# More first-product pairs issued as 512-column matmuls in a seven-product block multiplication

### What is the reference?

```python
x = attention(q, k, v, proj)                    # masked by hash buckets, gives 1536 x 512
h = x @ moe_w_in                                # 512 x 2048
g = np.where(h > 0, h, np.exp(np.minimum(h, 0)) - 1)
x = g @ moe_w_out                               # 2048 x 512
h = x @ moe2_w_in
g = s * np.maximum(h, 0) ** 2 + b
out = g @ moe2_w_out
```

### What was edited?

Which products are wide depends on the step. Steps 0 to 2 and step 8 keep narrow products. Steps 3 to 5 have two wide ones (indices 0, 4), and steps 6 and 7 have four (0, 1, 4, 5). From step 9 on, a step that follows a sum of x blocks on VectorE has four (0, 1, 4, 5), which is 16 steps, and the other 23 have six (0, 1, 3, 4, 5, 6). Bank sums for indices 5 and 6 get a second addition where they are wide (C12, C21), and the first ones are now called C12_HALF and C21_HALF. ScalarE's activation of the first half of the gate (L1192, f = 0) waits for C12 and no longer for C11. The number of wide products goes from 156 to 216. The new argument of `load_w` is not used by any call.

```diff
...
@@ -72,12 +73,13 @@
 W_PIECES = 4
 
-WIDE, WIDE_FROM = (0, 1, 3, 4), STEPS + 1
-
-P1_ALL, U2_HALF, U2, U4, U3_HALF, U3, C11_HALF, C12, C11, C22, C21 = range(1, 12)
-ALL_SUMS = range(1, 12)
-SUMS = len(ALL_SUMS)
+
+WIDE_MORE, WIDE_LESS = (0, 1, 3, 4, 5, 6), (0, 1, 4, 5)
+
+P1_ALL, U2_HALF, U2, U4, U3_HALF, U3, C11_HALF, C12_HALF, C11, C12, C22, C21_HALF, C21 = ALL_SUMS = range(1, 14)
+
+SECOND = {0: P1_ALL, 1: U2, 3: U3, 4: C11, 5: C12, 6: C21}
 
 BIT_PAIR = 2 * BITS
@@ -117,18 +119,38 @@
     return None
 
+@lru_cache(None)
 def wide(step):
-    return step >= WIDE_FROM
-
-def summed(step, n):
-
-    seconds = (P1_ALL, U2, U3, C11)
-    done = SUMS * step - len(seconds) * min(step, WIDE_FROM)
-    if wide(step):
-        return done + n
-
-    return done + n - sum(second <= n for second in seconds)
+
+    if step < 3 or step == STEPS:
+        return ()
+    if step < STEPS:
+        return WIDE_LESS if step > 5 else (0, 4)
+    return WIDE_LESS if x_by_vector(step - 1) else WIDE_MORE
+
+def x_step(step):
+
+    q, p = step // STEPS, step % STEPS
+    first = 0 if q else 1
+    return (T1, T3, T2, T4)[p - first] if q + 1 < 2 * CHUNKS and first <= p < first + 4 else None
+
+def x_by_vector(step):
+    return x_step(step) is not None
+
+@lru_cache(None)
+def summed(step, n=None):
+
+    if n is None:
+        return summed(step - 1, C21) if step else 0
+    return summed(step) + sum(m <= n for m in ALL_SUMS if is_sum(step, m))
+
+def is_sum(step, n):
+    return n not in SECOND.values() or any(SECOND[k] == n for k in wide(step))
 
 def operands(place, later):
...
@@ -918,7 +940,7 @@
                         pe.wait_ge(g_ready, 2 * step - 1)
                     elif n == 3 and step > 1:
                         pe.wait_ge(g_ready, 2 * step)
-                    if n == 4 and wide(step):
+                    if n == 4 and 0 in wide(step):
                         pe.wait_ge(added, summed(step, P1_ALL))
                     elif n == 4:
                         pe.wait_ge(p1_kept, step + 1)
@@ -936,7 +958,7 @@
                             pe.wait_ge(xb_split, 7 * (q - 1) + X_SPLIT[b])
                     w, x = [[t[m % 2][:, j] for t in pair] for pair, m, j in
                             (((wi_hi, wi_lo), step, a), ((xb_hi, xb_lo), q, b))]
-                    if n in WIDE and wide(step):
+                    if n in wide(step):
                         both = [xb[q % 2][:, :, b, k * Q:(k + 1) * Q] for k in range(DK)]
                         halves_of = h_ps[bank][:].rearrange("p (w n) -> p w n", w=2)
                         mm(halves_of, w[0][:, 0:P], both[0], start=True, stop=False)
@@ -1174,7 +1196,7 @@
                 layer, q, p = step // LAYER, step // STEPS, step % STEPS
                 act.wait_ge(product_done, NP * step + 1)
                 if step > 1:
-                    act.wait_ge(added, summed(step - 2, C11))
+                    act.wait_ge(added, summed(step - 2, C12))
                 copy(p1_sb[step % 2][:], h_ps[0][:, 0:Q]).then_inc(p1_kept, 1)
                 if step + 1 < 2 * LAYER:
                     if step:
@@ -1187,7 +1209,7 @@
                     if step == 1 and f == 1:
 
                         round_sums(step + 1)
-                    act.wait_ge(added, summed(step, C21 if f else C11))
+                    act.wait_ge(added, summed(step, C21 if f else C12))
                     wait(act, e_done, 2 * step - 1 + f)
                     nc.scalar.activation(r_sb[f][:], h_sb[f][:], ACT.Relu, scale=1.0 if layer else -1.0).then_inc(r_done, 1)
                     act.wait_ge(r_done, 2 * step + f + 1)
@@ -1391,7 +1413,7 @@
                 p1, u2, u4, u3 = [t[step % 2][:] for t in (p1_sb, u2_sb, u4_sb, u3_sb)]
                 first, other = slice(0, Q), slice(Q, CHUNK)
                 for n in part:
-                    if n in (P1_ALL, U2, U3, C11) and not wide(step):
+                    if not is_sum(step, n):
 
                         continue
                     if n == P1_ALL:
@@ -1399,12 +1421,11 @@
                         last = tt(p1, rest[0], p1, ALU.add)
                     elif n == U2_HALF:
                         dve.wait_ge(product_done, NP * step + 2)
-                        if wide(step):
+                        if 0 in wide(step):
                             dve.wait_ge(added, summed(step, P1_ALL))
                         else:
                             dve.wait_ge(p1_kept, step + 1)
-                            if step:
-                                dve.wait_ge(added, summed(step - 1, C21))
+                            wait(dve, added, summed(step))
                         last = tt(u2, bank[1], p1, ALU.add)
                     elif n == U2:
                         dve.wait_ge(added, summed(step, U2_HALF))
@@ -1423,19 +1444,25 @@
                         dve.wait_ge(product_done, NP * step + 5)
                         wait(dve, g_made, 2 * step)
                         last = tt(h_sb[0][:, first], bank[0], p1, ALU.add)
-                    elif n == C12:
+                    elif n == C12_HALF:
                         dve.wait_ge(product_done, NP * step + 6)
                         dve.wait_ge(added, summed(step, U4))
                         last = tt(h_sb[0][:, other], bank[1], u4, ALU.add)
+                    elif n == C12:
+                        dve.wait_ge(added, summed(step, C12_HALF))
+                        last = tt(h_sb[0][:, other], rest[1], h_sb[0][:, other], ALU.add)
                     elif n == C11:
                         dve.wait_ge(added, summed(step, C11_HALF))
                         last = tt(h_sb[0][:, first], rest[0], h_sb[0][:, first], ALU.add)
                     elif n == C22:
                         dve.wait_ge(added, summed(step, U3))
                         last = tt(h_sb[1][:, other], bank[2], u3, ALU.add)
-                    else:
+                    elif n == C21_HALF:
                         dve.wait_ge(product_done, NP * step + 7)
                         last = tt(h_sb[1][:, first], bank[3], u3, ALU.add)
+                    else:
+                        dve.wait_ge(added, summed(step, C21_HALF))
+                        last = tt(h_sb[1][:, first], rest[3], h_sb[1][:, first], ALU.add)
                     last.then_inc(added, 1)
 
             def gate(step, f):
```

More of the change, by code:

```diff
@@ L6 @@
 from contextlib import ExitStack
+from functools import lru_cache
 F32 = mybir.dt.float32
@@ L418, in load_v, with load_w @@
                 sp.dma_start(raw_v[par][:].rearrange("p t d -> p (t d)"), row(v_d, head)).then_inc(v_in[par], 16)
-            def load_w(step):
+            def load_w(step, tiles=range(2)):
                 layer, f, buf = step // LAYER, 2 * (step % STEPS), step % 2
@@ L425, in load_w @@
                 wait(sp, w_split, W_PIECES * (step - 2))
-                for n in range(2):
+                for n in tiles:
                     sp.dma_start(w_raw[buf][:, n * DM:(n + 1) * DM].rearrange("p (c n) -> p c n", n=P),
```

### What did one profiled run look like?

How to read it: one execution, slowest core, us unless ns; L and a number is a source line. 1 busy time by engine, 2 the same in 40 slices (tenths; PEclk the granted TensorE clock), 3 DMA queues, 4 the chain that set the end, 5 groups by cost and what they waited for, 6 DMA issues and landing times.

```text
span 732.2 us, 13751 instructions
## 1 busy us (share of the span) xinstructions
PE 725.4 (99%) x4305; PEld 648.7 (89%) x4305; DVE 605.3 (83%) x1341; ACT 501.3 (68%) x941; POOL 496.9 (68%) x436
## 2 busy tenths in 40 slices
PE   8999999999999999999999999999999999999998
PEld 6899999999999989988888888888888888888886
DVE  6888888888888987888888888788888888888875
ACT  8888888888886767575656666577565656575552
POOL 6778999999998787835654587677555454744340
PEclk9999999999999999999999999999999999999999
DMA  5786675675524232321111223232112211121101
GB/s 159 167 187 142 156 171 134 155 175 118 136 63 107 88 99 79 112 59 58 38 50 58 77 83 102 59 99 83 50 58 66 84 54 58 58 94 51 57 1 58
DMA packets 78287, 67.79 MB, mean 93 GB/s; under 512 B 9285, under 2 KB 66965, under 8 KB 78229
## 3 DMA queue, kind: packets, MB, share of 16 engines
q1 hardware_dynamic: 77940, 66.80, 34.2%
q10 hardware_dynamic: 288, 0.26, 0.1%
HBM read 46.23 MB, written 3.19 MB: 67 GB/s over the span
## 4 chain that ended last, share of the span: by engine, by line
PE 80%; POOL 9%; issue 4%; DMA 3%; DVE 3%; ACT 1%; SPq 0%; POOLq 0%; DVEq 0%
PE acc L969 34%; PE h_ps L949 17%; PE h_ps L944 5%; PE h_ps L942 5%; PE h_ps L945 5%; PE pt_ps L879 4%; PE pv_ps L894 2%; PE pv_ps L895 2%; PE s_ps L865 2%; PE s_ps L866 2%; POOL pt_lo L582 2%; POOL pt_hi L580 1%; DMA x_parts<-x_second 1%; DMA qqk<-qqk 1%; POOL x L598 1%
## 5 line engine op out<-in xcount | busy, mean ns | idle before, releaser
L644 POOL TENSOR_TENSOR wi_lo<-w_raw,wi_hi 128x512 fp32r<-128x512 f32 x96 | 98.6, 1027 | 185.1 <-ACT wi_hi L1065 182.5
L949 PE MATMUL h_ps<-xb,wi_hi 128*128 128x256 f32 x720 | 133.1, 282 | 0.6 <-DVE u_sb L1421 0.6
L649 POOL TENSOR_TENSOR wi_lo<-wi_sum,wi_hi 128x512 fp32r<-128x512 f32 x96 | 122.9, 1301 | 1.9 <-ACT wi_hi L1065 1.9
L949 PEld LDWEIGHTS h_ps<-xb,wi_hi 128*128 128x128 f32 x720 | 116.8, 189 | 5.3 <-DVE u_sb L1421 1.0
L1192 ACT ACTIVATE r_sb<-h_sb 128x512 f32<-128x512 f32 x96 | 60.0, 624 | 88.2 <-DVE h_sb L1432 78.5
L949 PE MATMUL h_ps<-xb,wi_lo 128*128 128x256 f32 x360 | 101.3, 282 | 0.0
L1252 DVE TENSOR_SCALAR_CACHE_REDUCE probs<-s_ps 128x768 f32<-128x768 f32 x96 | 91.8, 957 | 10.0 <-PE s_ps L866 7.0
L969 PE MATMUL acc<-g_hi,wo_late 128*128 128x512 f32 x288 | 91.9, 390 | 0.0
L969 PE MATMUL acc<-wo_late,g_hi 128*128 128x512 f32 x288 | 91.6, 390 | 0.0
L1071 ACT ACTIVATE probs<-probs,row_min 128x768 f32<-128x768 f32 x96 | 90.1, 938 | 2.0 <-DVE probs L1252 1.1
L879 PE MATMUL pt_ps<-ident_sb,probs 128*128 128x128 f32 x576 | 80.2, 274 | 1.0 <-DVE pt_lo L1259 0.9
(11 more groups left out here) (130 smaller groups left out, 1918.9 us busy)
## 6 DMA issues: line engine op xcount, KB each, us to landing
w_raw<-w_in_dram SPq DMA_DIRECT2D x96, 256.0 KB, 3.2
wo_raw<-w_out_dram SPq DMA_DIRECT2D x32, 256.0 KB, 2.9
raw<-qk_dram SPq DMA_DIRECT2D x15, 384.0 KB, 5.7
qqk<-kt SPq DMA_DIRECT2D x15, 384.0 KB, 4.4
raw_v<-v_dram SPq DMA_DIRECT2D x16, 192.0 KB, 5.5
x_parts<-x_second SPq DMA_DIRECT2D x16, 192.0 KB, 6.3
qqk<-qqk SPq DMA_DIRECT2D x15, 192.0 KB, 3.1
kt<-kt SPq DMA_DIRECT2D x15, 192.0 KB, 4.7
```

What stands on the lines that cost most here:

```text
L644: return nc.gpsimd.tensor_tensor(flat(lo[:, j]), w_raw[step % 2][:, cols], flat(hi[:, j]).bitcast(F32), ALU.subtract)
L649: return nc.gpsimd.tensor_tensor(flat(lo[:, j]), flat(full[:, j]), flat(hi[:, j]).bitcast(F32), ALU.subtract)
L949: last = mm(h_ps[bank][:, 0:Q], w[i][:, k * P:(k + 1) * P], x[j][:, k * Q:(k + 1) * Q], start=k == 0 and m == 0, stop=k == DK - 1 and m == 2)
```

### How long did it take before?

| What | Value |
|---|---|
| median of 3 runs | 733.94 us |
| the profiled execution's own time | 734.67 us |
| span of its profile | 732.2 us |
| granted TensorE clock, mean | 1.00 |
| PE (TensorE matmul) busy | 725.4 us (99%), 4305 matmuls |
| PEld (weight load) busy | 648.7 us (89%), 4305 loads |
| DVE (VectorE) busy | 605.3 us (83%), 1341 instructions |
| ACT (ScalarE) busy | 501.3 us (68%) |
| POOL (GpSimd) busy | 496.9 us (68%) |

### What did the forecast say?

The prediction took the distance between matmul starts on TensorE, busy 99% of the span, as the bound. Gains of 0.4 us in 23 steps and 0.4 us in steps 3 to 7 gave -0.8 us: 733.1 us, range 731.9 to 734.8.

### Did it help?

Run time stayed within half a per cent, down by 0.33%.

The changed kernel takes 731.91 us (median of 6 runs, 731.78 to 731.97), and the kernel before beside it 734.36 us (6 runs, 733.52 to 735.65). The ratio is 0.9967, 95% interval 0.9956 to 0.9978: faster by 2.45 us or 0.33%. Repeated on another occasion it took 732.14 us against 733.94 us, ratio 0.9972 (0.9961 to 0.9982).

The account below looks back on a forecast made before the run.

Parts of the forecast that it names:

- no change as the likeliest outcome: Whole kernel: chance of 0.60 for no change, beside 0.29 for faster and 0.11 for slower.
- The 16 steps with four wide products keep their time.: The 16 steps with four wide products were to keep their time, adding nothing to the gain.
- Six wide products give 0.02 us in each of 23 steps, 0.4 us.: TensorE, 23 steps: six wide products make about 4.91 us, 0.02 us less in each, 0.4 us in all.
- The loop of VectorE and ScalarE just takes the two additions.: Steps with six wide: two more VectorE additions at 0.34 us; 0.38 us idle before the next step's first sum just takes it.
- the forecast's strongest way to the other side: VectorE and ScalarE's loop becomes some 0.1 us longer than TensorE's step in the 23 steps, making 735.4 us.
- Steps 3 to 7 gain 0.4 us.: Early steps: 6 and 7 gain 0.10 us each, 3 to 5 about 0.06 each, together 0.4 us.

Follow-up runs that it names:

- the other part: Only the 16 steps behind a sum of x blocks changed, to wide indices 0, 1, 4, 5, against the kernel before: 733.18 us against 733.94 us, ratio 0.9988.
- both parts from step 9 on: Changed kernel with steps 0 to 8 all narrow, from 9 on as changed, against the kernel before: 732.22 us against 734.1 us, ratio 0.9977.

### Why the kernel became faster, and where the forecast was right and wrong

The forecast was 733.1 us within 731.9 to 734.8, 0.8 us less than before, with no change as the likeliest outcome; measured were 731.91 us, a gain of 2.45 us, three times the 0.8 us that was summed up. The time lies at the very edge of that range. The largest part of the gain, 1.1 us, comes from a term that the forecast put at nothing, and some 0.45 us from a part of the measured time that no trace shows. That the time still lies inside the range is luck.

**The main cause.** In the steps that come behind a sum of x blocks on VectorE, index 5 took over the second addition from index 3. In the kernel before, TensorE's last product waited in six of these 16 steps for VectorE's sum U3, which needed two additions there: step 20 took 5.55 us and step 28 5.46 us for their seven products, where 4.93 us is usual, and steps 25, 27, 33 and 35 took 5.03 to 5.07 us. Two other kernels that kept the old set from step 9 on show the same waits (5.56 us in step 20 and 5.44 to 5.45 us in step 28). With only this exchanged, and with as many matmuls and VectorE instructions as before, these two took 5.12 and 5.11 us, the small waits in four other steps were gone, and the two layers became 1.01 us shorter. The addition isn't saved, it moves behind the point at which TensorE waits. In the changed kernel as a whole these 16 steps gave 1.12 of the 1.53 us by which the layers became shorter.

**"The 16 steps with four wide products keep their time."** This is the step of the forecast that failed, and it hid the largest term, 1.01 us. The forecast read one step (37) that has no such wait, while the page gave 0.6 us of waiting for U3 over the whole kernel. That figure names only idle time of the matmul itself. The distance of starts around that wait in step 20 was 0.62 us where 0.12 us is usual, of which it shows 0.34, and the smaller delays in steps 25, 27, 33 and 35, some 0.1 us each, it does not show at all.

**"Six wide products give 0.02 us in each of 23 steps, 0.4 us."** Beside the other part they gave 0.42 us, and that the sum fits is partly luck. A step with six wide products is 0.03 us shorter from start to start (10.37 us for 10.40), which would be 0.7 us, and one wait takes 0.3 to 0.4 us back: in step 22 (5.36 us for 4.97) of the changed kernel, in step 32 (5.25 us for 4.93) with both parts from step 9 on. Its pace was well read: between wide products a narrow one already ran at 0.70 us, so six wide took 4.90 us for the seven and not much less. The Trainium skill (TensorE: Matmul & The Clock Gate, "Back-to-back issue gap") lists 518 cycles for a lone 512-column matmul and 262 for one of 256, which makes 1560 cycles wide and 1572 narrow, an estimate of 5 ns between the two. That the difference is small, the trace agrees; its size is another, 0.719 - 0.702 us = 17 ns for a product among its like.

**"The loop of VectorE and ScalarE just takes the two additions."** In most of the steps themselves it did: in step 37 the sum for the last bank ended 0.17 us before that product started with six wide ones, and 0.18 us with four. In the first steps with a sum of x blocks behind them it did not. With six wide products and the old set, VectorE began the sum of x blocks in step 17 1.09 us after TensorE's start, where it was 0.72 us, and steps 17, 25 and 33 took 5.28, 5.41 and 5.28 us. The layers were 0.65 us longer than before, though 92 matmuls fewer were issued. This was the forecast's strongest way to the other side, in a different place and smaller (it had 2.3 us). With the new set those three steps came back to 4.94 us. The two parts together gave 1.43 us where their sum alone was 0.36: the exchange makes the room in which the longer additions fit. One wait stays in a step that itself has six wide products, step 22 or step 32. It follows an idle stretch of 0.46 us of VectorE that no kernel without six wide products has, and whose cause is open.

**"Steps 3 to 7 gain 0.4 us."** They gained 0.14. Four wide in steps 6 and 7 gave 0.09 each as said, and two wide in steps 4 and 5 gave 0.03 each and not 0.06: the narrow product behind a lone wide one took 0.71 to 0.72 us, not 0.70. Step 3 lost 0.09. Its first product is now wide, so the fifth one, which uses the same bank, waits for VectorE's second addition for it, where it waited for ScalarE's copy alone. Two of VectorE's weight sums ahead of that addition take 0.73 and 1.51 us in this step, where 0.42 us is usual:

```profile
251.31 0.73 DVE L1359 TENSOR_TENSOR wi_sum<-w_raw 128x256 f32<-128x256 f32 x1
251.97 1.51 DVE L1361 TENSOR_TENSOR wi_sum<-w_raw 128x256 f32<-128x256 f32 x1
...
254.79 0.42 DVE L1421 TENSOR_TENSOR p_sb<-h_ps,p_sb 128x256 f32<-128x256 f32 x1
```

```profile
255.11 0.28 PE L971 MATMUL h_ps<-xb,wi_lo 128*128 128x256 f32 x1
255.26 0.50 PE L964 MATMUL h_ps<-xb,wi_hi 128*128 128x512 f32 x1
255.60 0.39 PE L966 MATMUL h_ps<-xb,wi_lo 128*128 128x256 f32 x2
```

These rows are the timelines of VectorE and TensorE in the changed kernel. The addition ends at 255.21. The fifth product starts 0.15 us after the matmul before it (255.11 to 255.26) instead of 0.12, and its next row 0.34 us later instead of 0.23. In the kernel before the two weight sums were as long (0.76 and 1.51 us), and the step took its usual 5.03 us.

**What the forecast could not have had.** Only 1.4 to 1.5 us of the gain lies in the layers. The spans say the same: their medians over the repeated runs are 731.6 us before and 730.25 us changed. The measured time less the span has a median of 2.33 us over 29 runs of the kernel before and of 2.31 us with only the exchange in the 16 steps, which both issue 4305 matmuls. In the changed kernel and in the other parts, which issue fewer, it is 1.85 to 1.89 us. That is 0.45 us, outside all that a trace shows. 56 empty instructions added on TensorE's queue left it at 1.85 us, but they aren't counted by the profile, so the length of the program is neither shown nor ruled out as its cause. On the second occasion 1.44 + 0.45 = 1.9 us accounts for the 1.8 us measured. On the first, 2.45 us, the remaining half microsecond is within the scatter of the kernel before, 733.52 to 735.65 us; the attention part, which is the same code, began the layers anywhere from 231.3 to 233.7 us.

Not tried was why the first weight sum is long in step 20 of the kernel before (1.06 us) and in step 28 (0.94 us), which is what makes VectorE late in these two. The load for step 20 was issued at 426.72 us and such loads land 3.2 us later in the median, so that the sum, begun at 429.67 us, waits for its data is likely, but argued, not shown.

### What carries over to other kernels?

When an engine is nearly full, ask not how much work it has but which of its results the other engine waits for, and put the optional work behind that point; here this made the layers 1.01 us shorter with not one matmul fewer, while 92 matmuls fewer without it made them 0.65 us longer. Compare the length of every step from the distances of starts before calling a group of steps unchanged, since one typical step says nothing of the few that wait, and the idle time of a matmul understates what a wait costs. Two edits that share the same slack have to be tried together as well as alone, for one may lose alone and gain beside the other.

### What did the hardware show that was not expected?

- Seven products with four wide and seven with six differ by 0.03 us only (4.93 and 4.90 us), against 0.10 us from none to four: a narrow product behind two wide ones starts its matmuls at nearly the wide pace (0.70 to 0.71 us), and one behind a narrow one takes 0.72. Behind a lone wide one it took 0.71 to 0.72 us (steps 4 and 5 of the changed kernel).
- A matmul that had to wait for a semaphore costs beyond the wait: the row behind it starts 0.34 us later instead of 0.24 (435.15 to 435.49 us in the kernel before, 403.03 to 403.37 us with six wide products alone).
- In each of the four traces with six wide products, and in none of the other four, VectorE stood idle for 0.46 us ahead of one bank sum (452.78 us in the changed kernel), and TensorE's last product of that step came 0.3 to 0.4 us late.
- The measured time less the profile's span is 2.3 to 2.4 us for two programs and 1.85 to 1.89 us for five others that differ from them in which products are wide.
